# Sliding-window attention before two expert layers: score tiles of 64 rows in units of two head pairs, one broadcast normalisation, copies and weight casts on ScalarE

**Trace summary.** The page is one execution under the profiler, slowest core; times in us unless marked ns, Lnnn a source line. Parts: engine busy times, 40 slices in busy tenths (PEclk is TensorE's granted clock), DMA queues, the critical chain, the costliest instruction groups (busy, mean ns, idle before and its releaser), DMA issues.

```text
span 541.3 us, 7777 instructions
## 1 busy us (share of the span) xinstructions
PE 475.9 (88%) x2604; PEld 358.4 (66%) x2605; DVE 388.0 (72%) x932; ACT 271.2 (50%) x699; POOL 208.0 (38%) x207
## 2 busy tenths in 40 slices
PE   2968989688889899989997996999999999599693
PEld 1434548467678778875554585899988788466371
DVE  3968885999987787898689837777778789512240
ACT  1646664554546656556565745666565665201000
POOL 6323323777765555550000004555555554300100
PEclk9989999899999999999999997999999999979798
DMA  7557752121910104005345240000010000250000
GB/s 166 151 149 228 182 173 61 39 59 44 217 32 0 60 0 109 0 2 170 109 110 134 68 156 1 2 0 1 2 58 2 0 2 0 67 186 21 19 21 20
DMA packets 26904, 38.18 MB, mean 71 GB/s; under 512 B 2840, under 2 KB 15896, under 8 KB 26864
## 3 DMA queue, kind: packets, MB, share of 16 engines
q1 hardware_dynamic: 26384, 36.10, 24.5%
q0 software_dynamic: 480, 1.57, 0.9%
HBM read 30.59 MB, written 7.08 MB: 70 GB/s over the span
## 4 chain that ended last, share of the span: by engine, by line
DVE 38%; PE 38%; POOL 7%; ACT 7%; DMA 6%; issue 3%; SPq 1%; POOLq 0%; DVEq 0%; PEld 0%; ACTq 0%
PE bank L524 33%; DVE h_den L1117 7%; POOL h_den L456 6%; DVE h_den L1114 5%; DVE h_den L1123 3%; ACT h_inv L850 3%; DMA stage<-wh 3%; PE bank L564 3%; ACT h_inv L852 3%; DVE w_hi L1087 3%; DVE neg_max L1095 2%; DVE prob L1074 2%; DVE h_num L1129 2%; DVE h_num L1138 2%; DVE h_num L1136 2%
## 5 line engine op out<-in xcount | busy, mean ns | idle before, releaser
L456 POOL TENSOR_TENSOR h_den<-h_den,h_abs 128x384 f32<-128x384 f32 x64 | 84.1, 1314 | 199.1 <-DVE h_den L1123 199.1
L524 PE MATMUL bank<-w_hi,g_hi 128*128 128x512 f32 x192 | 79.5, 414 | 21.3 <-POOL g_lo L461 19.1
L524 PE MATMUL bank<-x_hi,w_hi 128*128 128x384 f32 x256 | 88.1, 344 | 0.0
L524 PE MATMUL bank<-x_hi,w_lo 128*128 128x384 f32 x256 | 86.3, 337 | 0.0
L524 PE MATMUL bank<-x_lo,w_hi 128*128 128x384 f32 x256 | 86.0, 336 | 0.0
L845 ACT CAST g_hi<-h_num 128x384 fp32r<-128x384 f32 x64 | 32.9, 514 | 93.8 <-DVE h_num L1129 85.2
L524 PE MATMUL bank<-w_hi,g_lo 128*128 128x512 f32 x192 | 77.2, 402 | 0.0
L524 PE MATMUL bank<-w_lo,g_hi 128*128 128x512 f32 x192 | 77.1, 401 | 0.0
L1114 DVE SCALAR_TENSOR_TENSOR h_den<-h_den,coef,h_inv 128x384 f32<-128x384 f32 x64 | 40.0, 624 | 40.0 <-ACT h_inv L852 39.7
L461 POOL TENSOR_TENSOR g_lo<-h_num,g_hi 128x384 fp32r<-128x384 f32 x64 | 64.6, 1009 | 8.0 <-ACT g_hi L845 7.7
L446 POOL TENSOR_TENSOR w_lo<-stage,w_hi 128x512 fp32r<-128x512 f32 x32 | 45.7, 1428 | 54.9 <-DVE w_hi L1087 54.9
(11 more groups left out here) (162 smaller groups left out, 807.3 us busy)
## 6 DMA issues: line engine op xcount, KB each, us to landing
stage<-wh SPq DMA_DIRECT2D x32, 256.0 KB, 3.8
kt<-kh SPq DMA_DIRECT2D x28, 244.0 KB, 5.0
vt<-vh SPq DMA_DIRECT2D x14, 256.0 KB
qt<-qh SPq DMA_DIRECT2D x14, 224.0 KB, 4.1
vt<-vh SPq DMA_DIRECT2D x14, 224.0 KB
result<-kt SPq DMA_DIRECT2D x1, 3072.0 KB, 17.4
x_dram<-x2s SPq DMA_DIRECT2D x12, 256.0 KB, 2.4
w1s<-w SPq DMA_DIRECT2D x1, 2048.0 KB, 8.0
```

The source lines that it names most:

```text
L456: nc.gpsimd.tensor_tensor(h_den[:, i % 2], h_den[:, i % 2], h_abs[:, i % 2], ALU.mult).then_inc(den_ready, 1)
L524: return nc.tensor.matmul(dst, lhsT, rhs, start=start, stop=stop)
```

**Timings so far.**

| | before |
|---|---|
| time, median of 3 (lowest to highest) | 542.06 us (541.23 to 542.75) |
| span of the profiled execution | 541.3 us |
| busy: PE / DVE / ACT / POOL | 475.9 / 388.0 / 271.2 / 208.0 us |
| share of the chain that ended last: PE / DVE / POOL / ACT / DMA | 38 / 38 / 7 / 7 / 6 % |

**Task.**

```python
# B, H, S, D = 2, 8, 768, 64; n_sink 4, window 128; d_model 512, d_ff 2048; 8 experts
scores = q @ k.T / sqrt(D)
keep = (key < n_sink) | ((query - key >= 0) & (query - key < window))
scores = where(keep, scores, -1e9); scores -= scores.max(-1)
a = exp(scores); a /= a.sum(-1) + 1e-9
x = (a @ v)                                   # heads side by side: 1536 x 512
h = x @ w_in                                  # 1536 x 2048
g = (a0 + a1*h + a2*h**2 + a3*h**3) / (1 + |b0||h| + |b1| h**2 + 1e-6)
x2 = g @ w_out                                # 1536 x 512
# then top-1 routing of the rows of x2 over 8 experts (512 -> 1024 -> 512, ReLU), capacity 384
```

**Change tried.** Attention works on units of two head pairs, 14 a batch. Scores are matmuls of 64 rows, one for each head, into two banks, one bank for each half of the rows; the keys lie in one dense tile, so the zeroed halves, the memsets that make them and the second key transfer go (the zeros for the output come from a small tile). One reduction takes the four maxima of a unit, and one multiplication with a broadcast operand divides all four blocks. Keys are cut 122 and 122 rather than 128 and 116, so that one copy takes a turned pair out of PSUM. The high parts of the weights are made on ScalarE, 14 of them during attention and 18 in the hidden stage, and in the order in which the matmuls need them; the first hidden block no longer waits for 16 split chunks. The tail of the odd group moves from attention of batch 1 into the hidden stage of batch 1. PSUM banks are dealt out anew.

```diff
-KB = KC - P
+KH = KC // 2
 TILES = -(-S // QT)
 STEPS = TILES * PAIRS
+UNITS = STEPS // 2
...
-W_EARLY = 20
+W_EARLY = UNITS
+
+W_ORDER = sorted(range(2 * FB), key=lambda c: (c - LEAD, 1) if c < FB else (c - FB - 0.5, 0))
+W_POS = {c: i for i, c in enumerate(W_ORDER)}
...
-TAIL_ATT = 2
+TAIL_ODD = 2
...
-    kt, _, kt_end = place("kt", [P, 2, PAIRS, 2, KC], fp32, arena)
+    kt, _, at = place("kt", [P, 2, PAIRS, KC], fp32, arena)
+    prob, _, kt_end = place("prob", [P, 2, 4, KC], fp32, at)
     vt, _, at = place("vt", [P, 2, 2, DM], fp32, kt_end)
-    prob, _, at = place("prob", [P, 3, 2, KC], fp32, at)
-    qt, qt_at, at = place("qt", [P, 2, PAIRS, QT], fp32, at)
-    prob_t, _, at = place("prob_t", [P, 2, 4, QT], fp32, at)
-    stage, stage_at, at = place("stage", [P, STAGES, CHUNK], fp32, at)
+    prob_t, _, at = place("prob_t", [P, 4, 4, QT], fp32, at)
...
-    bank = [nc.alloc_psum_tensor(f"bank{i}", [P, 512], fp32) for i in range(8)]
+    banks = nc.alloc_psum_tensor("bank", [P, 8, 512], fp32)
+    bank = [banks[:, i, :] for i in range(8)]
...
-    def hidden_bank(i):
-
-        return bank[6 + i] if i < 2 else bank[i % 3]
+    def unit_scores(v):
+
+        return banks[0:QT, 2 * (v % 2):2 * (v % 2) + 2, :].rearrange("q h (p c) -> q h p c", c=HALF)[:, :, :, 0:KC]
+
+    def hidden_bank(b, i):
+
+        return bank[3] if b == 0 and i == 3 else bank[i % 3]
+
+    TAIL_BANK = (bank[3], bank[7])
+    DOWN_BANK = (bank[4], bank[5], bank[6])
...
+            c = W_ORDER[i]
+            sp.dma_start(stage[:, i % STAGES, :], wh[:, c * CHUNK:(c + 1) * CHUNK]).then_inc(stage_in[i % STAGES], 16)
         def keys(b, t):
             s = t % 2
             if t >= 2:
-                sp.wait_ge(s_ready, b * STEPS + (t - 1) * PAIRS)
+                sp.wait_ge(s_ready, b * UNITS + (t - 1) * 2)
             sp.dma_start(qt[:, s], qh[b, t]).then_inc(kq_in[s], 16)
-            if b == 0 and t < 2:
-
-                sp.wait_ge(kz_ready, 2 * t + 2)
-            for h in range(2):
-                sp.dma_start(kt[h * D:(h + 1) * D, s, :, h, :], kh[b, t, h * D:(h + 1) * D]).then_inc(kq_in[s], 16)
+            sp.dma_start(kt[:, s], kh[b, t]).then_inc(kq_in[s], 16)
...
+                sp.wait_ge(zeros_made, 1)
+                sp.dma_start(out.rearrange("(p t) c -> p (t c)", p=P).rearrange("p (u d) -> p u d", d=ZW),
+                             zeros[:].broadcast_to([P, N * DM // P // ZW, ZW])).then_inc(zero_out, 16)
...
-        for i in range(W_EARLY):
-            weight_low(i)
-
         for b in range(B):
+            if b == 0:
+                for i in range(UNITS):
+                    weight_low(i)
...
-            def scores(b, s):
-                t, r = divmod(s, PAIRS)
-                if r == 0:
+            def mask(b, v):
+                t = v // 2
+                if b == 0 and v % 2 == 0:
+
+                    pe.wait_ge(c_made, MASK_OF[t] + 1)
+                if v >= 2:
+
+                    pe.wait_ge(exp_ready, b * UNITS + (v - 1))
+                elif b > 0:
+
+                    pe.wait_ge(num2_ready, b * HSTEPS)
+                    if v == 1:
+
+                        pe.wait_ge(gates_in, (b - 1) * GROUPS + 1)
+                for h in range(2):
+                    mm(unit_scores(v)[:, h], ident_b[0:QT, 0:QT],
+                       masks[:, MASK_OF[t]:MASK_OF[t] + 1].broadcast_to([QT, 2, KC]), True, False)
+
+            def scores(b, v):
+                t, w = divmod(v, 2)
+                if w == 0:
                     cnt = (TILES + 1 - t % 2) // 2
-                    pe.wait_ge(kq_in[t % 2], b * (cnt * 48) + (t // 2 + 1) * 48)
+                    pe.wait_ge(kq_in[t % 2], b * (cnt * 32) + (t // 2 + 1) * 32)
                     pe.wait_ge(q_scaled, b * TILES + (t + 1))
-                    if b == 0:
-
-                        pe.wait_ge(c_made, MASK_OF[t] + 1)
-                if s >= 2:
-
-                    pe.wait_ge(exp_ready, b * STEPS + (s - 1))
-                elif b > 0:
-
-                    pe.wait_ge(num2_ready, b * HSTEPS)
-                dst = bank[s % 2][0:QT, 0:2 * KC].rearrange("p (h c) -> p h c", h=2)
-                mm(dst, ident_b[0:QT, 0:QT], masks[:, MASK_OF[t]:MASK_OF[t] + 1].broadcast_to([QT, 2, KC]), True, False)
-                mm(dst, qt[:, t % 2, r], kt[:, t % 2, r], False, True).then_inc(s_ready, 1)
+                for p in range(2):
+                    for h in range(2):
+                        half = slice(h * D, (h + 1) * D)
+                        last = mm(unit_scores(v)[:, h, p], qt[half, t % 2, 2 * w + p], kt[half, t % 2, 2 * w + p],
+                                  False, p == 1)
+                last.then_inc(s_ready, 1)
             def turn(s):
-
-                pe.wait_ge(p_ready, b * STEPS + (s + 1))
+                v, p = divmod(s, 2)
+                if p == 0:
+                    pe.wait_ge(p_ready, b * UNITS + (v + 1))
                 if s >= 2:
                     pe.wait_ge(pt_ready, b * STEPS + (s - 1))
-                elif b > 0 and s == 1:
+                elif b > 0 and s == 0:
                     pe.wait_ge(x2_ready, b * (GROUPS * GTILES))
                 for h in range(2):
-                    for k, w in enumerate((P, KB)):
+                    for k in range(2):
                         j = 2 * h + k
-                        last = nc.tensor.transpose(bank[2 + s % 2][0:w, j * QT:(j + 1) * QT],
-                                                   prob[0:QT, s % 3, h, k * P:k * P + w], ident[0:QT, 0:QT])
+                        last = nc.tensor.transpose(bank[4 + p][0:KH, j * QT:(j + 1) * QT],
+                                                   prob[0:QT, v % 2, 2 * h + p, k * KH:(k + 1) * KH], ident[0:QT, 0:QT])
                 last.then_inc(pt_psum, 1)
             def values(s):
                     if t >= 2:
                         pe.wait_ge(xlo_ready, b * TILES + (t - 1))
-                for k, w in enumerate((P, KB)):
+                for k in range(2):
                     for h in range(2):
-                        last = mm(bank[4 + t % 2][h * D:(h + 1) * D, r * QT:(r + 1) * QT],
-                                  vt[0:w, t % 2, k, (2 * r + h) * D:(2 * r + h + 1) * D],
-                                  prob_t[0:w, s % 2, 2 * h + k], k == 0, k == 1)
+                        last = mm(bank[6 + t % 2][h * D:(h + 1) * D, r * QT:(r + 1) * QT],
+                                  vt[0:KH, t % 2, k, (2 * r + h) * D:(2 * r + h + 1) * D],
+                                  prob_t[0:KH, s % 4, 2 * h + k], k == 0, k == 1)
                 last.then_inc(o_ready, 1)
...
                     pe.wait_ge(xlo_ready, b * TILES + SUMS_AT)
-                    pe.wait_ge(split_lo, W_CHUNKS // 2)
-                    if b > 0:
-                        pe.wait_ge(gates_in, b * GROUPS)
-                if i >= 5:
+                if i < 2:
+
+                    pe.wait_ge(exp_ready, b * UNITS + (UNITS - 1))
+                if i >= 3 and not (b == 0 and i == 3):
                     pe.wait_ge(num2_ready, b * HSTEPS + (i - 2))
+                if b == 0 and i < FB:
+
+                    pe.wait_ge(split_lo, W_POS[f] + 1)
                 for k in range(KD):
-                    w = slice(k * FF + f * P, k * FF + (f + 1) * P)
+                    w = slice(f * CHUNK + k * P, f * CHUNK + (k + 1) * P)
                     x = (slice(None), k, slice(g * GT, (g + 1) * GT))
-                    last = three(hidden_bank(i)[:, 0:GT], (w_hi[:, w], w_lo[:, w]), (x_hi[x], x_lo[x]),
...
             if b == 0:
+                mask(b, 0)
                 scores(b, 0)
-                scores(b, 1)
-            for s in range(STEPS):
-                if s + 2 < STEPS:
-                    scores(b, s + 2)
-                else:
-
-                    hidden(s + 2 - STEPS)
-                turn(s)
-                if s >= 1:
-                    values(s - 1)
-
-                if b > 0 and 0 <= s - TAIL_ATT < TAIL:
-                    tail(b * GROUPS - 1, s - TAIL_ATT)
-            hidden(2)
-            values(STEPS - 1)
-            for i in range(3, LEAD):
-                hidden(i)
+            mask(b, 1)
+            scores(b, 1)
+            for v in range(UNITS + 2):
+                if 1 <= v <= UNITS:
+                    turn(2 * v - 2)
+                    turn(2 * v - 1)
+                if v + 2 < UNITS:
+                    mask(b, v + 2)
+                    scores(b, v + 2)
+                elif b == 0 or v <= UNITS:
+
+                    hidden(v + 2 - UNITS)
+                if v >= 2:
+                    values(2 * v - 4)
+                    values(2 * v - 3)
+            if b > 0:
+                tail(b * GROUPS - 1, 0)
+                hidden(3)
+            hidden(4)
             for i in range(LAG, HSTEPS + LAG):
                 if LEAD <= i < HSTEPS:
                     hidden(i)
                 elif i == HSTEPS + LAG - 2 and b + 1 < B:
+                    mask(b + 1, 0)
                     scores(b + 1, 0)
```

(202 more changed lines are left out.)

28 lines of the change are left out of this document (11 added, 17 removed).

**Outcome.** Change in run time: +30.1%.

The kernel after takes 704.35 us (median of 4, 703.86 to 706.24) against 541.64 us of the kernel before on the same chip: 1.301 times as long, 95% interval 1.295 to 1.307. Forecast were 516 us.

The account below looks back on a forecast made before the run. Attention was taken as held by TensorE and VectorE in turn, afterwards with ScalarE's list longest in batch 0. Savings 11 + 14 + 2 + 8 - 5 = 30 us, less some waits and non-overlap, gave 516 us, 8 in 10 between 501 and 531.

Parts of the forecast that it names:

- The second step: Attention: units priced by engine work, 3.9 and 3.5 us for 4.7, with no wait for keys counted.
- The forecast's way to a slower kernel: Attention: ScalarE waits for weight transfers and turned blocks, units take 5 us, 18 hidden steps stretch, tail on top: 548 us.
- The third step: Attention: ScalarE's list sets 3.9 us a unit in batch 0; batch 1 takes 3.5, with 64-row matmuls overlapping.
- The prices behind it: Attention, per unit: VectorE multiplication about 1.1 us; TensorE about 3.4 us if 64-row halves overlap, likelier, 4.2 if not.
- The forecast's start: Attention before the change: either batch needs about 2.3 to 2.4 us a dense step, 4.7 a unit.
- the 14 that its sum has: Attention of batch 1: units of 3.5 us for 4.7 save 14 us.
- The fourth step: Hidden stage of batch 0: steps of 5.25 us against 4.14 without casts; twelve make 13 us, 8 counted as GpSimd becomes tight.
- The move of the odd tail: Hidden stage of batch 1: the tail costs about 5 us back, near 0.5 us in each routing step.
- the start and batch 0: Start and attention of batch 0: 2 us saved without the memsets and 11 us from shorter units.
- the 2 us forecast for the start: Start of the kernel: 2 us saved without the memsets.

**Why the prediction was wrong.**

**The main cause is the shape of two transfers that the forecast never priced.** The forecast was 516 us; the kernel took 704.35 for 541.64 before. By its stages, attention of batch 0 lost 78.6 us (the first hidden block begins at 171.4 us for 92.8) and attention of batch 1 with the last steps ahead of it 61.6. Cutting the keys 122 and 122 made the value transfers 122 and 118 partitions wide. They then ran with a DMA share of 0.13 at 51 GB/s, two engines of sixteen, and weight chunks, queries and keys queued behind them needed those engines as well: keys landed after 10.5 us instead of the 4.9 that they took with nothing but the value transfers made wide. With pieces of 112 partitions and a small rest, and nothing else edited, the kernel took 605.15 instead of 704.35 us; and the kernel before, with its value transfers cut into 122 and 106 plus small rests, took 633.84 instead of 540.78 us. So of the 163 us lost, this cause is worth 99 taken out of the new kernel, and it costs 93 put into the old one. The forecast read the cut only as one copy for two.

**The second step that failed is that units keep the lead of the transfers.** In TensorE's list the values of a unit now come four units after its scores, which is eight of the old steps; before, they came three steps after them. SyncE's queue held the next keys and weight chunks behind a value transfer that waits for such a multiplication (180.2 us in ten waits). So the keys of a tile had a lead of 10.9 us in the kernel before (issued at 42.22 us, used at 53.09) and have none in the kernel after (issued at 46.37 us, when TensorE has had nothing to do since about 42.7). The forecast's way to a slower kernel, 548 us, had ScalarE wait for weight transfers at 5 us a unit, and no wait for keys; a slower kernel had a chance of 0.05. With the narrow transfers a unit took 12 us (24.0 us a tile of two units). With wide transfers, putting the keys ahead of the values in the queue brought 605.15 to 582.66 us, and putting the weight chunks ahead as well 549.66 us. Keys first alone, with the narrow transfers kept, brought 704.35 only to 663.86 us. The low clock came with the stalls: TensorE's granted clock was 0.64 from 42 to 66 us, where before it was 0.91 in 40 to 60 us. The page TensorE: Matmul & The Clock Gate of the Trainium skill, section What's actually happening, says that the clock follows how busy the engine has been; the trace agrees, with 0.50 in the stretches without work.

**The third step is that the work of the busiest engine sets the length of a unit (3.9 us in batch 0, 3.5 in batch 1).** With wide transfers, keys first and weight chunks ahead, a unit still took 5.1 us. VectorE takes its instructions in order, and the low part of x, which waits for ScalarE, stood ahead of the next maximum: 50.0 us of waiting. With that instruction one unit later in the order, the kernel took 528.87 us, and a unit 3.5 us in batch 1, as forecast, and 4.25 us in batch 0, where 3.9 was forecast (8.5 us a tile from 27.67 to 61.69 us). In batch 1 it is TensorE that fills the unit, with 27.06 us of work in 29 (265 to 294 us), ahead of ScalarE with 24.46. The prices behind it were about right: the multiplication takes 1.17 us for the estimated 1.1, and the 64-row matmuls do overlap. A unit of them starts at 39.84 and gives way to the next matmuls at 40.84 us, 1.0 us, where two steps of the kernel before need 1.64 (twice 44.65 to 45.47 us). The forecast's start, 4.7 us a unit before the change, was read too low: the scores of the kernel before begin 2.64 us apart in batch 0 and 2.48 in batch 1, 5.3 and 5.0 us a unit. And 14 units at 4.7 less 3.5 us give 16.8 us for batch 1, not the 14 that its sum has.

**The fourth step is the gain in the hidden stage of batch 0, forecast at 8 us.** A step with weights takes 5.29 us, against 5.21 us before (115.49 less 110.28 in its chain), although the cast of 1.0 us left VectorE. In the kernel before VectorE was full (start us, us, what):

```profile
110.28 1.00 DVE w_hi L1087
111.28 0.62 DVE h_den L1114
111.93 1.53 DVE h_den L1117
...
115.49 1.00 DVE w_hi L1087
```

Now VectorE waits 1.0 us a step for ScalarE, and a chain through VectorE, GpSimd and ScalarE holds the step. In it the second instruction on h_den takes 1.6 us beside GpSimd's subtraction for the low part of the weights, which starts 0.1 us earlier, and 0.56 us without one; making the subtraction 32 columns wide instead of 512 brought the step to 4.26 us. So taking the cast off VectorE was not enough to shorten these steps. And there are 18 such steps for 12, the last five at 6.0 us, because in the new order of chunks their low part comes just ahead of the matmuls that need it. From the first hidden block on ScalarE to the matmuls behind the third block of x2 that the tail turns, the kernel before takes 100.6 us (92.8 to 193.4) and the one after 116.2 (171.4 to 287.6): 16 us lost, where 8 were to be gained. The page SBUF — State Buffer of the Trainium skill, section SBUF: two separate sides, says that GpSimd and a VectorE instruction with two inputs from SBUF take turns for the whole instruction; the trace agrees: in one such step of the 549.66 us kernel GpSimd runs 119.48 to 120.77 us, and VectorE's instruction, recorded from 119.58, ends at 121.18 us, 0.41 us after GpSimd.

**The move of the odd tail, forecast to cost 5 us, was sized rightly.** From GpSimd's first instruction in the hidden stage of batch 1 (324.93 us before, 480.73 after) to the end of the span, the kernel before takes 216.4 us and the one after 221.5: 5.1 us for the 5 forecast.

The stages of the kernel with wide transfers and all three orders changed (keys, weight chunks, low part of x) say what is left of the sum. Against the kernel before, it is 15.2 us ahead when the first hidden block begins (77.6 for 92.8 us), where the start and batch 0 were forecast at 13. It loses 15.6 us in the hidden stage of batch 0 (77.6 to 193.8 us), where 8 were to be gained. It gains 17.6 us from there to the hidden stage of batch 1 (193.8 to 307.7 us for 193.4 to 324.9), where 14 were forecast, and loses 5.0 after it. That makes 528.87 us for the forecast 516: once the waits are gone, the hidden stage of batch 0, misjudged by 24 us, is the term that is off, and the two attention stages give a little more than forecast. Of the 2 us forecast for the start 1.5 came: the first scores start at 8.38 us there and at 9.90 us in the kernel before.

**What to carry to other kernels.**

When a tile is cut anew, look at every transfer whose partition count changes with it: value transfers of 122 and 118 rows cost this kernel 99 us against pieces of 112 rows and a small rest, which move the same data. When work is grouped into longer units, go through each in-order queue, SyncE's and VectorE's alike, and ask of every entry whether something needed sooner stands behind it; the lead in steps shrinks as the unit grows. And a cast taken off VectorE bought nothing here while the other half of the split runs on GpSimd beside it.

**What the runs showed of the hardware.**

Narrow transfers delayed those behind them in the queue, although these had kept their shape: 488 KB of keys landed after 10.5 us behind narrow value transfers and after 4.9 us behind wide ones. The issue on SyncE's queue became slow as well: behind two narrow transfers the issue of the 8 KB of sink values took 2.55 us (at 42.60 us), and 0.3 us with wide transfers ahead of it. VectorE's second instruction on h_den (128x384, two inputs in SBUF) takes 0.56 us alone and 1.6 us when GpSimd's subtraction of 1.29 us starts 0.1 us ahead of it. Matmuls of 64 rows in the two halves of the rows overlap: eight of 244 columns pass in 1.0 us, and the same scores as matmuls of 128 rows in 1.64.
